# Ten warm-up matmuls ahead of the first product instead of twelve behind it

## The chip, the cores and the metric

The kernel runs on one core of a Trainium2 chip. The metric is the device time of one execution in microseconds. Three executions before the change took 557.80, 556.19 and 556.86 us; the median is 556.86 us.

## The reference

Three layers follow one another on 14336 tokens (4 sequences of 3584) with 192 features.

```python
# 1. dynamic convolution: softmax over 7 taps per token and head, weighted sum of the last 7 tokens
w = softmax(weight_gen, axis=-1)                       # (4, 3584, 8, 7)
out = einsum('bshk,bskhg->bshg', w, x_unf)             # 8 heads of 24 features
# 2. soft mixture of experts with 8 x 4 slots
logits = x @ phi                                       # (14336, 32)
slot_input = softmax(logits, axis=0).T @ x             # (32, 192)
slot_out[e] = relu(slot_input[e] @ w1[e]) @ w2[e]      # 8 experts, 192 -> 1024 -> 192
x = softmax(logits, axis=1) @ slot_out
# 3. hard mixture: one expert per token by argmax, scaled by its probability and an output gate
out[mask] = gate_w * sigmoid(x @ w_output_gate)[e] * (relu(x[mask] @ w1[e]) @ w2[e])
```

All of it is in float32.

## The kernel before, in words

The kernel writes one program for each engine by hand and orders them by semaphores. Tokens lie 112 to a partition. The first stage, to about 180 us, walks over them in 14 chunks of 8 tokens per partition (1536 columns). The two expert layers follow, the last as 28 blocks of 512 tokens.

In a chunk of the first stage VectorE (DVE) makes five tap products, one per tap, each 128x1536 (line 1012): x shifted by a token, times that tap's weight. Each signals `tap`, the fifth `last_tap`. GpSimd (POOL) makes the other two products (line 417) and adds them (line 428), which signals `pool_add`. TensorE adds up by transposing: a term is 12 transposes of 128x128 blocks of one product into three PSUM banks (line 687, `add_term`); there are five terms for DVE's products and one, `pool_term`, for GpSimd's sum. Each term waits for its own product. The last term's transposes signal `x_ps` after each four, and ScalarE (ACT) then copies one bank to `xcT` (line 507). From xcT TensorE makes the logits (line 729, 16 matmuls), ACT copies them to `logT` (line 523), and DVE takes their maximum (line 1017, `chunk_max`) before it goes on with products 3 and 4 of the next chunk. TensorE also turns xcT back (line 718) and sums the slots (line 755).

On TensorE's queue, step c holds: `pool_term` of chunk c-1, `slot_sums` of c-2, `logits` of c-1, terms 0 and 1 of c, two turns back of c-1, term 2 of c, two more turns back, the logits' rows of c-1 and terms 3 and 4 of c. In step 0 that leaves the five terms alone, and step 1 begins with the pool term of chunk 0. On DVE's queue, step c holds the products 0 to 2 of c, the maximum of c-1, the sums of the weights of c+1, and the products 3 and 4 of c.

Ahead of step 0 TensorE's queue has five waits and then the call of `keep_warm` (lines 793 to 798). `keep_warm(n, to)` issues n matmuls of the identity with itself, 256 columns wide, whose result nobody reads (line 736). Here they write to the bank that the logits use later. The waits are: `c_ready` 5 (GpSimd's constants, the identity among them), `rep_ready` 8 (eight small copies of ACT, lines 555 and 556), `ph_in` 64 (four loads of phi, issued by SyncE at lines 315 to 318), `one_set` 1 (GpSimd's last memset) and `tap` 1 (DVE's first product). The first term of chunk 0 waits for `tap` 1 as well (line 697).

SyncE issues the loads in order. The x of chunk c+2 waits until DVE and GpSimd are through with chunk c, since it takes the place of its x (lines 302, 303 and 311).

Of the kernel before, what the change touches and what calls it, by code (L numbers as in the profile page):

```python
# [58 lines left out]
def mixed_experts(nc, x, weight_gen, phi, s_w1, s_w2, w_gate, w_ogate, h_w1, h_w2, out):  # L59
# [19 lines left out]
    with ctx:  # L79
# [110 lines left out]
        p_logT, p_L = bank[6][:, 0:2 * P], bank[6][:, 0:2 * P]  # L190
# [8 lines left out]
        def sem(name):  # L199
            return ctx.enter_context(nc.semaphore(name))  # L200
# [9 lines left out]
        tap, last_tap = sem("tap"), sem("last_tap")  # L210
# [58 lines left out]
        def chunk_loop(eng, step):  # L269

            for c in range(4):
                step(c, c % 2)
            with eng.Fori(4, C - 3, 2) as c:
                step(c, 0)
                step(c + 1, 1)
            for c in range(C - 2, C + 1):
                step(c, c % 2)
# [404 lines left out]
        def _(pe):  # L682
# [50 lines left out]
            def keep_warm(n, to=bank[3]):  # L733

                for _ in range(n):
                    nc.tensor.matmul(to[:, 0:2 * P], ident[:, :], ident[:, :].unsqueeze(1).broadcast_to([P, 2, P]),  # L736
                                     start=True, stop=True)
# [53 lines left out]
                    nc.tensor.matmul(P_TOP, rep[:, :], neg_top[:, :], start=True, stop=True).then_inc(nt_ps, 1)  # L791

            pe.wait_ge(c_ready, 5)
            pe.wait_ge(rep_ready, 8)
            pe.wait_ge(ph_in, 64)
            pe.wait_ge(one_set, 1)
            pe.wait_ge(tap, 1)
            keep_warm(12, p_logT)
            chunk_loop(pe, step)


# [574 lines left out]
```

## Time and profile before

| what | value |
|---|---|
| median of three runs | 556.86 us |
| the profiled execution: its own time | 556.78 us |
| its span, first to last instruction | 555.0 us |
| mean granted TensorE clock | 0.996 |
| TensorE busy (share of the span) | 532.7 us (96%) |
| DVE, ACT, POOL busy | 441.3, 290.1, 168.6 us |
| chain that ended last, by engine | TensorE 92%, ACT 2%, DMA 2%, DVE 1% |

Times in the rows are microseconds from the span's start, unless marked ns. Engines are PE (TensorE's matmuls), PEld (its weight loads), DVE, ACT, POOL and SP; a q behind the name is the engine's instruction queue. L736 is line 736 of the kernel. "out<-in" are the program's tensors, buffer numbers left out, and xN the count. Matmuls overlap in the pipeline and their ends are modelled, so a stretch of busy PE is no measure of its rate; the spacing of the records is.

### The profile page before, as it was taken

To read this page: it belongs to the slowest core of one execution; us is meant where nothing else is said; L and a number is where in the kernel's file an instruction comes from. 1 tells how busy PE (TensorE), PEld (TensorE's weight loads), DVE (VectorE), ACT (ScalarE), POOL (GpSimd) and SP (SyncE) were. 2 spreads that over 40 slices of the span, in tenths; PEclk is the share of its full clock that TensorE was granted. 3 is DMA by queue.
4 is the path that set the end of the run, shared out by engine and by line. 5 is a ranking of instruction groups with operands and counts; after the bars stand their busy time and mean duration, and the time that the engine had idled before them with its cause. 6 is when DMAs were issued, how large, how long until landed. Compare 5 with 4: busy or idle time off the path is not lost.

```text
span 555.0 us, 13116 instructions
## 1 busy us (share of the span) xinstructions
PE 532.7 (96%) x4236; PEld 493.7 (89%) x4236; DVE 441.3 (80%) x956; ACT 290.1 (52%) x670; POOL 168.6 (30%) x105
## 2 busy tenths in 40 slices
PE   2999999999999998999999999999999999999995
PEld 1889998899988467999999999999999999999994
DVE  6789999999998635677788777787777777777875
ACT  2144544445444644555566555666555665555652
POOL 5968788888881243000000000000000000000000
PEclk9999999999999999999999999999999999999998
DMA  7545566765410903000001000001000001000011
GB/s 251 174 174 174 174 205 237 218 203 172 141 76 4 338 4 113 30 30 30 28 28 57 28 28 28 28 28 57 28 28 28 28 38 47 28 28 28 28 57 33
DMA packets 21028, 48.05 MB, mean 87 GB/s; under 512 B 2188, under 2 KB 13708, under 8 KB 19336
## 3 DMA queue, kind: packets, MB, share of 16 engines
q1 hardware_dynamic: 20880, 47.42, 25.4%
q10 hardware_dynamic: 120, 0.28, 0.2%
q8 instruction: 15, 0.25, 0.2%
q14 instruction: 13, 0.11, 0.1%
HBM read 36.68 MB, written 11.01 MB: 86 GB/s over the span
## 4 chain that ended last, share of the span: by engine, by line
PE 92%; ACT 2%; DMA 2%; DVE 1%; issue 1%; ACTq 0%; POOL 0%; SPq 0%; DVEq 0%; POOLq 0%
PE bank L911 30%; PE bank L687 19%; PE bank L913 14%; PE bank L898 10%; PE bank L718 3%; PE bank L729 3%; PE bank L870 3%; PE bank L736 2%; PE bank L889 2%; ACT xcT L507 2%; PE bank L755 1%; PE bank L819 1%; PE bank L840 1%; DMA x_raw<-in_x 1%; DMA w1e<-in_moe_w 1%
## 5 line engine op out<-in xcount | busy, mean ns | idle before, releaser
L911 PE MATMUL bank<-w2s,h_hi 128*128 128x384 f32 x896 | 266.3, 353 | 0.0
L913 PE MATMUL bank<-w2s,h_lo 128*128 128x192 f32 x896 | 224.3, 250 | 0.0
L1278 DVE SCALAR_TENSOR_TENSOR h_lo<-bank,h_hi 128x512 fp32r<-128x512 f32 x224 | 154.9, 692 | 43.6 <-ACT h_hi L633 36.2
L633 ACT ACTIVATE h_hi<-bank 128x512 fp32r<-128x512 f32 x224 | 135.6, 605 | 97.3 <-PE bank L898 94.0
L913 PEld LDWEIGHTS bank<-w2s,h_lo 128*128 128x128 f32 x896 | 170.4, 190 | 9.3
L911 PEld LDWEIGHTS bank<-w2s,h_hi 128*128 128x128 f32 x896 | 169.0, 189 | 0.2
L1012 DVE TENSOR_TENSOR prod<-x_raw,bank 128x1536 f32<-128x1536 f32 x70 | 119.8, 1745 | 1.1 <-DMA x_raw<-in_x 1.0
L687 PE MATMUL bank<-ident,prod 128*128 128x128 f32 x1020 | 118.6, 273 | 0.0
L687 PEld LDWEIGHTS bank<-ident,prod 128*128 128x128 f32 x1020 | 112.0, 141 | 5.5 <-issue 4.5
L440 POOL COPY c_tok<-c_hl 128x512 f32 (+1 forms) x28 | 17.1, 616 | 273.2 <-PE bank L870 266.0
L898 PE MATMUL bank<-cT,gs 128*128 128x512 f32 x224 | 94.5, 423 | 0.1
L417 POOL TENSOR_TENSOR prod<-x_raw,w_pool 128x1536 f32<-128x1536 f32 x28 | 79.3, 2833 | 26.6 <-DVE w_pool L997 19.6
L623 ACT ACTIVATE y_lo<-bank,coef 128x192 f32<-128x192 f32 x112 | 41.5, 425 | 29.6 <-PE bank L913 29.6
L1293 DVE SCALAR_TENSOR_TENSOR y_all<-bank,coef,y_lo 128x192 f32 (+1 forms) x84 | 29.9, 411 | 20.3 <-ACT y_lo L623 20.3
L428 POOL TENSOR_TENSOR prod<-prod 128x1536 f32<-128x1536 f32 x13 | 45.1, 3469 | 1.9
L507 ACT COPY xcT<-bank 128x512 f32<-128x512 f32 x42 | 21.9, 594 | 43.7 <-PE bank L687 43.7
L513 ACT COPY xc<-bank 128x384 f32<-128x384 f32 x56 | 24.1, 484 | 36.3 <-PE bank L718 36.2
L898 PEld LDWEIGHTS bank<-cT,gs 128*128 128x128 f32 x224 | 42.0, 188 | 0.5 <-DVE gs L1261 0.5
L736 PE MATMUL bank<-ident 128*128 128x256 f32 x60 | 17.3, 434 | 10.7 <-DVE prod L1012 10.7
L736 PEld LDWEIGHTS bank<-ident 128*128 128x128 f32 x60 | 12.2, 216 | 13.1 <-issue 11.3
L718 PE MATMUL bank<-ident,xcT 128*128 128x128 f32 x168 | 23.1, 274 | 0.2 <-ACT xc L513 0.2
L718 PEld LDWEIGHTS bank<-ident,xcT 128*128 128x128 f32 x168 | 19.1, 141 | 1.0 <-ACT xc L513 0.5
(131 smaller groups left out, 446.0 us busy)
## 6 DMA issues: line engine op xcount, KB each, us to landing
x_raw<-in_x SPq DMA_DIRECT2D x13, 1344.0 KB, 5.7
out<-y_all SPq DMA_DIRECT2D x27, 384.0 KB, 2.3
sw<-in_moe_w SPq DMA_DIRECT2D x8, 768.0 KB, 8.6
w_raw<-in_weight_gen SPq DMA_DIRECT2D x14, 224.0 KB, 7.9
sw2b<-in_moe_w SPq DMA_DIRECT2D x1, 3072.0 KB, 16.1
sw2a<-in_moe_w SPq DMA_DIRECT2D x2, 768.0 KB, 7.5
sw2b<-in_moe_w SPq DMA_DIRECT2D x1, 1536.0 KB, 8.2
x_raw<-in_x SPq DMA_DIRECT2D x1, 768.0 KB, 5.3
```

The source lines that it names most:

```text
L417: nc.gpsimd.tensor_tensor(prod[:, dst, :].rearrange("p (a g) -> p a g", g=G), xs, ws, ALU.mult).then_inc(pool_tap if k == KV else pool_las ...
L428: nc.gpsimd.tensor_tensor(prod[:, KV + par, :], prod[:, KV + par, :], prod[:, KV + 2, :], ALU.add).then_inc(pool_add, 1)
L623: nc.scalar.mul(y_lo[:, s, :], p_y[s][:, D:2 * D], coef[:, par, s:s + 1]).then_inc(ylo_sb, 1)
L633: nc.scalar.activation(h_hi[:, fc % 4, :], p_h[fc % 2][:, :], ACT.Relu).then_inc(hi_sb, 1)
L687: mm = nc.tensor.matmul(p_conv[n // 4][:, n % 4 * P:(n % 4 + 1) * P], prod[:, src, n * P:(n + 1) * P], ident[:, :], start=(first and n % 4 ...
L718: mm = nc.tensor.transpose(p_back[i % 2][:, r * P:(r + 1) * P], xcT[:, n * P:(n + 1) * P], ident[:, :])
L736: nc.tensor.matmul(to[:, 0:2 * P], ident[:, :], ident[:, :].unsqueeze(1).broadcast_to([P, 2, P]), start=True, stop=True)
L898: nc.tensor.matmul(p_h[fc % 2][:, :], gs[:, fc * P:(fc + 1) * P], cT[:, par, :], start=True, stop=True).then_inc(h_ps, 1)
L911: nc.tensor.matmul(p_y[s][:, 0:2 * D], h_hi[:, fc % 4, s * P:(s + 1) * P], w2s[:, fc, :], start=(fc == 0), stop=False)
L913: mm = nc.tensor.matmul(p_y[s][:, D:2 * D], h_lo[:, fc % 4, s * P:(s + 1) * P], w2s[:, fc, 0:D], start=False, stop=(fc == FC - 1))
L1012: nc.vector.tensor_tensor(prod[:, k, :].rearrange("p (a g) -> p a g", g=G), xs, ws, ALU.mult).then_inc(tap if k < KV - 1 else last_tap, 1)
L1278: nc.vector.scalar_tensor_tensor(h_lo[:, fc % 4, :], p_h[fc % 2][:, :], 0.0, h_hi[:, fc % 4, :].bitcast(F32), ALU.max, ALU.subtract).then_ ...
```

## The change

The call of `keep_warm` moves up, to behind the first of the five waits, with 10 matmuls in place of 12. The wait for `tap` at this place goes. The other three waits stand behind the warm-up now.

```diff
             pe.wait_ge(c_ready, 5)
+            keep_warm(10, p_logT)
             pe.wait_ge(rep_ready, 8)
             pe.wait_ge(ph_in, 64)
             pe.wait_ge(one_set, 1)
-            pe.wait_ge(tap, 1)
-            keep_warm(12, p_logT)
             chunk_loop(pe, step)
```

## Rows read from the trace of the kernel before

**Rows 1.** The page: busy time, share of the span and instructions of each engine.

```profile
PE 532.7 (96%) x4236; PEld 493.7 (89%) x4236; DVE 441.3 (80%) x956; ACT 290.1 (52%) x670; POOL 168.6 (30%) x105
```

**Rows 2.** Chain that ended last, 0 to 40 us: start, us, what.

```profile
8.82 1.76 DVE prod L1012
...
10.72 7.58 PE bank L736 x24
18.31 7.00 PE bank L687 x64
...
25.33 1.57 ACT xcT L507 x3
...
26.95 1.07 PE bank L729 x16
...
33.84 3.07 PE bank L687 x28
```

**Rows 3.** Line 736 by stretch: stretch, length, PE and PEld busy (count), clock, DMA, GB/s.

```profile
10.72:15.00 4.28, 4.28 (x10) 3.47 (x11) 1.00 0.39 134
```

**Rows 4.** Order of time, 0 to 35 us, all engines: start, us, engine, line, operation.

```profile
3.61 0.29 DVE L1128 TENSOR_REDUCE part<-ident 128x4 f32<-128x128 f32 x1 [2.49 <-POOL rank L396]
...
5.31 0.58 SPq L318 DMA_DIRECT2D phi_sb<-in_moe_phi  x1
...
7.03 0.21 ACT L556 COPY repT<-ident 32x32 f32<-32x32 f32 x1
...
18.84 0.35 SPq L311 DMA_DIRECT2D x_raw<-in_x  x1
```

**Rows 5.** Order of time of DVE, then two sums of POOL: chunks 0 to 3.

```profile
11.02 3.41 DVE L1012 TENSOR_TENSOR prod<-x_raw,bank 128x1536 f32<-128x1536 f32 x2
...
17.07 1.74 DVE L1012 TENSOR_TENSOR prod<-x_raw,bank 128x1536 f32<-128x1536 f32 x1
...
19.85 5.08 DVE L1012 TENSOR_TENSOR prod<-x_raw,bank 128x1536 f32<-128x1536 f32 x3
28.49 0.43 DVE L1017 TENSOR_REDUCE bank<-logT 128x1 f32<-128x256 f32 x1 [3.56 <-ACT logT L523]
...
29.63 1.74 DVE L1012 TENSOR_TENSOR prod<-x_raw,bank 128x1536 f32<-128x1536 f32 x1
...
31.76 1.74 DVE L1012 TENSOR_TENSOR prod<-x_raw,bank 128x1536 f32<-128x1536 f32 x1
...
40.26 0.43 DVE L1017 TENSOR_REDUCE bank<-logT 128x1 f32<-128x256 f32 x1 [0.65 <-ACT logT L523]
...
52.03 0.43 DVE L1017 TENSOR_REDUCE bank<-logT 128x1 f32<-128x256 f32 x1 [0.40 <-ACT logT L523]
...
15.55 3.46 POOL L428 TENSOR_TENSOR prod<-prod 128x1536 f32<-128x1536 f32 x1
...
25.85 3.45 POOL L428 TENSOR_TENSOR prod<-prod 128x1536 f32<-128x1536 f32 x1
```

**Rows 6.** Line 687, 18 to 27 us: duration in ns (min/median/max), first and last start.

```profile
L687 PE MATMUL bank<-ident,prod x72: 272/273/273, 18.1 to 25.9; 128*128 128x128 f32 x72
```

**Rows 7.** Busy time by stretch: PE, PEld, DVE, ACT, POOL (counts), clock, DMA, GB/s.

```profile
18.30:26.10 7.80, 7.80 (x73) 7.63 (x70) 6.63 (x7) 0.77 (x2) 7.52 (x5) 1.00 0.82 284
...
28.00:37.80 9.80, 9.80 (x95) 9.63 (x96) 9.28 (x11) 4.32 (x11) 5.23 (x4) 1.00 0.33 120
...
69.00:80.60 11.60, 11.60 (x123) 10.42 (x121) 11.56 (x15) 5.27 (x14) 10.01 (x4) 1.00 0.68 208
...
212.50:215.00 2.50, 1.35 (x7) 0.87 (x6) 0.00 (x0) 0.00 (x0) 0.00 (x0) 1.00 0.99 290
...
550.80:551.20 0.40, 0.00 (x0) 0.00 (x0) 0.00 (x0) 0.00 (x0) 0.00 (x0) 0.76 0.75 242
```

**Rows 8.** DMA issues of one kind: count, KB each, median us to landing.

```profile
x_raw<-in_x SPq DMA_DIRECT2D x13, 1344.0 KB, 5.7
...
phi_sb<-in_moe_phi SPq DMA_DIRECT2D x2, 16.0 KB, 4.5
```

## The prediction

> **What bounds the kernel now.** I began with the page: TensorE is busy in 96% of the span and DVE in 80% [rows 1]. A busy TensorE needn't be the bound, so next came the chain of work that ended last, in order of time, for the first 28 us [rows 2]. There the chain runs through the x transfer, the first product on VectorE (DVE), then 7.58 us of warm-up matmuls (line 736), then 7.00 us of transposes (line 687), the xcT evictions on ACT and the first logits. So the warm-up lies bare on the chain: the first product is ready at 10.57 us, and nobody transposes it before 18.31. Third, DVE's order of time [rows 5]: it doesn't wait for TensorE at all up to 24.93 and then stands still for 3.56 us until logT of chunk 0 comes at 28.49. Later in the stage a chunk takes 11.60 us, in which TensorE is busy for all 11.60 and DVE for up to 11.56 [rows 7]: two engines nearly level, TensorE just ahead.
>
> **The change, part by part.** *Where the warm-up goes.* It now waits only for c_ready to reach 5. A DVE instruction that waits for the same count starts at 3.61 [rows 4], so I put the first warm-up matmul at 3.65. One matmul leaves two records. Before, 10 of the 24 records fell in the first 4.28 us (0.428 us each) [rows 3] and the other 14 in the 3.1 us from 15.0 to the first transpose at 18.1 (0.22 each) [rows 2, 6]: half rate, then full rate, which is 1.2 and then 2.4 GHz. (The clock column says 1.00 there too; it shows no change that came before its first record, so the spacing is what tells.) Twenty records cost 4.28 + 10 x 0.22 = 6.5 us and end at 10.2, before the product's 10.57. Were all 20 at half rate they would end at 3.65 + 8.56 = 12.2.
>
> *The waits that now come behind it.* rep_ready is complete at 7.24 (last copy 7.03 + 0.21) and the last phi load, issued at 5.31 with 4.4 to 4.5 us to landing, is there at about 9.8 [rows 4, 8]. Both lie before 10.57. The removed wait for tap costs or saves nothing by itself: the first term waits for the same semaphore.
>
> *The first chunk's terms.* Transposes at full rate go at 7.00/64 = 0.109 us each, so a term of 12 takes 1.31. Before, all 72 ran in one piece. Now each term waits for its product. Product 0 ends at 10.57, products 1 and 2 by 14.43 (11.02 + 3.41), product 4 at 18.81, and GpSimd's sum at 19.01 [rows 2, 5]. So TensorE, which needs 1.31 per term, gets one in some 2.1 us, and keeps up. If the warm-up ended only at 12.2, terms 0 to 3 would run to 17.4, still ahead of product 4; the gap of some 0.8 us ahead of each term hides the delay. Term 4 starts about 0.15 behind its product, as the first matmul did [rows 2], at 18.96. It and the first four transposes of GpSimd's sum, which release the first xcT copy, are 16 transposes: 15 x 0.109 + 0.27 (the length of the last record [rows 6]) = 1.91, so 20.9 instead of 25.31. That is **4.4 us** earlier.
>
> *What is late next.* ACT's copies and the logits follow at once, and logT of chunk 0 would be there at 28.49 - 4.4 = 24.1. DVE, whose work up to 24.93 doesn't move, is then the later one: its maximum starts at 24.93 instead of 28.49, a gain of 3.56 only. What TensorE needs of it are products 3 and 4 of chunk 1, which move from 31.37 and 33.50 to 27.8 and 29.9 [rows 5]. TensorE reached these terms at 33.84 [rows 2] and 35.15; now at 29.4 and 30.7. So it has 1.6 and 0.8 us in hand, and keeps the 4.4. GpSimd's sum of chunk 1 ends at 29.30 as before [rows 5], and is wanted at 32.1. DVE makes up its lag in the idle time that it had: 0.65 us ahead of the next maximum and 0.40 ahead of the one after that [rows 5], which takes its gain to 4.2 and then to the full 4.4. The transfer of chunk 2's x doesn't move: issued at 18.84, median 5.7 us to landing, wanted by the products behind product 4 of chunk 1, so after 29.9 [rows 4, 5, 8]. Chunk 3's x is issued behind product 4 of chunk 1, so it moves with DVE.
>
> *The sum.* From chunk 3 on every issue hangs on a semaphore of this chain (the loads on products, the expert weights on the gate, the stores on rows), so the shift should go through to the end. The profiled execution took 556.78 us (span 555.0 and 1.8 around it), within 0.1 of the median of the three runs, 556.86. 556.78 - 4.4 = **552.4**. The two matmuls left out count for nothing beyond that, since the early warm-up is hidden.
>
> *A rule that speaks against the change.* Transposes alone kept the clock so far: in 18.3 to 26.1 and in 28.0 to 37.8 TensorE ran practically nothing else, at 1.00 and at 0.10 to 0.11 us each [rows 7]. The Trainium skill ("TensorE: Matmul & The Clock Gate", Part 4: PE-mode transpose) says that the full clock doesn't engage for transposes. By that rule the clock would fall between the warm-up and the first logits, and the time would be that of rival 3, 558.3 or more, instead of 552.4; the stretches named disagree with it as far as unbroken transposes go.
>
> **The rivals.** *1. DVE takes the bound.* If its lag weren't made up, the gain would be the 3.56 us that it can start its maximum earlier: 556.78 - 3.56 = 553.2. For it: DVE is within 0.04 us of TensorE in the fuller chunks [rows 7]. Against it: the two idle pieces of 0.65 and 0.40 [rows 5], and the hand of 0.8 us at term 4. I count it with the forecast, a tenth.
>
> *2. The clock falls in part of chunk 0 and rises again.* TensorE is busy for only 1.31 of about 2 us from 10.7 to 18.9, and the trace has no such stretch for transposes. The thinnest stretch of its kind that kept 1.00, in a row of other matmuls, is 212.5 to 215 with 1.35 of 2.5 us busy [rows 7]. At the end of the kernel the engine was empty when the clock fell, in 550.8 to 551.2 (mean 0.76 [rows 7]); the gaps here are under 1 us. At half rate a term takes 2.62 us. If the fall comes at term 2 (14.6), the first copy is released at 14.6 + 40 x 0.219 = 23.4, a gain of 1.9; if the lower clock then also holds through the logits, 1.07 more is lost: 554.9 to 556.0.
>
> *3. Slower: the clock falls at once and is won back only by a new warm-up.* Six terms at half rate are bound by TensorE, not by products: the first copy is released at 10.72 + 64 x 0.219 = 24.7, 0.6 before today's, and the kernel has no warm-up left. If it takes another 4.28 us at half rate from there, as in the warm-up [rows 3], half of that, 2.1, is lost: 556.78 - 0.6 + 2.1 = 558.3. It decides as soon as the half rate lasts more than 1.2 us beyond chunk 0. If transposes could hold the clock but never raise it, a chunk would cost up to another 11.6 us, and 13 of them 150: 707. For it: no row shows the clock rise under transposes. Against it: the unbroken stretches at 1.00.
>
> *4. The change doesn't do what it says.* If the warm-up is worthless by 10.6 (the clock gone already), that is rival 3. If it is late for a reason that I don't see, say a code load, it may end at 13.7 (18.96 less four terms) at no cost, so a start up to 7 is covered. No separate price.
>
> **How the numbers follow.** Forecast, with rival 1: 0.74, between 551.6 and 553.4 (the runs before lay within 0.9 of their median). Rival 2: 0.13, 553.4 to 556. Rival 3: 0.09, most of it at 557 to 560 and about 0.02 far above. The rest, 0.04, is a gain lost for a reason not seen, within 0.3%. The range of 551.3 to 555.2 holds the first case and two thirds of rival 2, some 0.82. Faster by over 0.3%, that is under 555.2 (about what a measurement of this kernel can tell from no change): 0.74 + 0.08 = 0.82. Slower by over 0.3%, above 558.5: 0.07. Within: 0.11.
>
> **What would show it.** Line 736's first record near 3.65 and its 20th ended by 12.2; 12 transposes behind each product, spaced 0.109; the first xcT copy at 20.9; DVE's idle time before its first maximum gone; later chunks earlier by 4.4 and DVE idle less than 0.4 us before the third maximum; the same 11.60 per chunk. Transposes spaced 0.219 anywhere in chunk 0, or a clock under 1.00 before 26 us, show rivals 2 and 3. If chunk 3 starts only 3.6 earlier, it is rival 1. The forecast is wrong if the transposes of chunk 0 end within 1.5 us of today's, or if a later transfer is waited for that wasn't before.

## The result, and the profile after

The changed kernel took 552.25 us (median of 4 runs, 551.94 to 552.63), the kernel before 556.53 beside it (4 runs). The ratio is 0.9923, 95% interval 0.9908 to 0.9938: faster by 4.3 us. The prediction was 552.4, with a gain of 4.4. The profiled execution took 552.63 us, span 550.8, against 556.78 and 555.0: 4.15 and 4.2 less. Line numbers behind 798 are one lower than before. How near the time came to the forecast is in part luck: the median of the kernel before was 556.53, 557.73 and 557.93 us in the three rounds of runs of this document, so the ratio is the safer measure.

On the page, the row of busy times answers to [rows 1]. TensorE is busy 0.5 us longer than before although it runs 4 records fewer. What shrank is its idle time, from 22.3 us (555.0 - 532.7) to 17.6 (550.8 - 533.2).

```profile
PE 533.2 (97%) x4232; PEld 493.0 (90%) x4232; DVE 441.2 (80%) x956; ACT 289.5 (53%) x670; POOL 168.5 (31%) x105
```

The chain that ended last, from 0 to 45 us (start, us, what), answers to [rows 2]:

```profile
3.34 5.79 DMA x_raw<-in_x
...
10.88 0.61 DVE rw L981
11.50 3.32 DVE prod L1011 x2
14.82 0.60 DVE bank L986
15.43 1.65 DVE prod L1011
17.08 0.48 DVE bank L990
17.55 1.66 DVE prod L1011
19.21 0.04 issue
19.26 1.98 PE bank L687 x16
21.24 0.02 issue
21.26 1.57 ACT xcT L507 x3
22.84 0.04 issue
22.88 1.07 PE bank L729 x16
...
29.78 3.07 PE bank L687 x28
```

The warm-up has left the chain, and 48 of the 64 transposes with it. In their place stand DVE's products and three small DVE instructions between them; TensorE enters only behind product 4, with the 16 transposes of the sum. The first xcT copy starts at 21.26 instead of 25.33.

The order of time from 0 to 42 us shows where the warm-up and the terms lie now, and DVE's maxima and product 4 of chunk 1 (28.50), which answer to [rows 3, 5]; the last line is from the same view of DVE, further on:

```profile
3.62 7.03 PE L736 MATMUL bank<-ident 128*128 128x256 f32 x20 [3.62 <-POOL rank L396]
...
11.12 1.50 PE L687 MATMUL bank<-ident,prod 128*128 128x128 f32 x12 [0.47 <-DVE prod L1011]
13.21 3.19 PE L687 MATMUL bank<-ident,prod 128*128 128x128 f32 x24 [0.60 <-DVE prod L1011]
17.14 1.53 PE L687 MATMUL bank<-ident,prod 128*128 128x128 f32 x12 [0.73 <-DVE prod L1011]
19.26 2.84 PE L687 MATMUL bank<-ident,prod 128*128 128x128 f32 x24 [0.60 <-DVE prod L1011]
...
25.23 0.42 DVE L1016 TENSOR_REDUCE bank<-logT 128x1 f32<-128x256 f32 x1
...
28.50 1.74 DVE L1011 TENSOR_TENSOR prod<-x_raw,bank 128x1536 f32<-128x1536 f32 x1
...
36.26 0.42 DVE L1016 TENSOR_REDUCE bank<-logT 128x1 f32<-128x256 f32 x1
...
47.97 0.43 DVE L1016 TENSOR_REDUCE bank<-logT 128x1 f32<-128x256 f32 x1 [0.34 <-ACT logT L523]
```

Four of the five terms of DVE's products wait 0.47 to 0.73 us and then run in some 1.5. The third shares a row with the second, 3.19 us for both, so it waits less than 0.2. The last row holds term 4 and GpSimd's sum, which come without a gap. DVE no longer waits for logT at its first two maxima, and 0.34 us at the third.

The shift holds to the end of the stage. The logits of chunks 12 and 13 start on the chain, before and after:

```profile
166.91 1.07 PE bank L729 x16
179.99 1.07 PE bank L729 x16
```

```profile
162.84 1.07 PE bank L729 x16
175.93 1.07 PE bank L729 x16
```

That is 4.07 and 4.06 us, the same as at the first copy (25.33 - 21.26 = 4.07) 140 us earlier.

### The profile page after: what moved, and what is told of

Same layout as the page of the kernel before. It is cut to its first block, busy times and chain, and to the rows that moved or that the text cites. A ratio compares the mean times of both kernels' runs of the same rounds, so it can differ in the third digit from the quotient of the medians.

```text
span 550.8 us, 13108 instructions
## 1 busy us (share of the span) xinstructions
PE 533.2 (97%) x4232; PEld 493.0 (90%) x4232; DVE 441.2 (80%) x956; ACT 289.5 (53%) x670; POOL 168.5 (31%) x105
## 4 chain that ended last, share of the span: by engine, by line
PE 90%; DVE 3%; ACT 2%; DMA 2%; issue 1%; ACTq 0%; POOL 0%; SPq 0%; DVEq 0%; POOLq 0%
PE bank L910 31%; PE bank L687 19%; PE bank L912 14%; PE bank L897 10%; PE bank L718 3%; PE bank L729 3%; PE bank L869 3%; PE bank L888 2%; ACT xcT L507 2%; PE bank L755 1%; PE bank L818 1%; DVE prod L1011 1%; DMA x_raw<-in_x 1%; PE bank L839 1%; DMA w1e<-in_moe_w 1%
## 5 line engine op out<-in xcount | busy, mean ns | idle before, releaser
L869 PE MATMUL bank<-ident,c_tok 128*128 128x128 f32 x112 | 18.2, 285 | 0.0
## 6 DMA issues: line engine op xcount, KB each, us to landing
sw2b<-in_moe_w SPq DMA_DIRECT2D x1, 3072.0 KB, 16.2
```

The lines of the kernel that those rows point to most:

```text
L869: mm = nc.tensor.transpose(p_cT[:, s * P:(s + 1) * P], v, ident[:, :])
```

## The experiments

The best measure of the mechanism within a profile is the time from the start of DVE's first product, which waits for a transfer, to the start of the first xcT copy. Times of this table are from each kernel's profiled execution; ratios are to the kernel before, timed in turn with it.

| kernel | product 0 | first copy | between | ratio (95%) |
|---|---|---|---|---|
| before | 8.82 | 25.33 | 16.51 | 1 |
| changed | 9.21 | 21.26 | 12.05 | 0.9923 (0.9908 to 0.9938) |
| e1, 10 late | 8.84 | 24.77 | 15.93 | 0.9984 (0.9974 to 0.9994) |
| e2, none | 8.86 | 20.92 | 12.06 | 0.9928 (0.9914 to 0.9942) |
| e3, 18 early | 9.07 | 21.12 | 12.05 | 0.9927 (0.9913 to 0.9941) |
| e4, 26 early | 8.62 | 25.19 | 16.57 | 0.9968 (0.9957 to 0.9978) |
| e5, reorder | 8.91 | 19.91 | 11.00 | 0.9908 (0.9892 to 0.9923) |
| e6, reorder, none | 9.36 | 20.36 | 11.00 | 0.9903 (0.9888 to 0.9918) |
| e7, changed again | 8.93 | 20.98 | 12.05 | 0.9918 (0.9905 to 0.9932) |

**e1: is it the place or the count?** The kernel before with

```diff
-            keep_warm(12, p_logT)
+            keep_warm(10, p_logT)
```

> The kernel before with 10 instead of 12 warm-up matmuls, still behind the first product. Theory (the gain is the warm-up's place): only two matmuls at the full clock are saved, four records of 0.22 us, so 0.9 us less than before, about 555.6. Rival (the count of matmuls, not the place, makes the gain): 4.3 us less, about 552.2.

Measured: 0.9984, which is 0.9 us less (0.0016 x 557.7), with 0.3 to 1.5 in the interval. In the profile the warm-up is 0.58 shorter (7.00 us for 7.58). So the count is worth about what the theory said, and 4.3 us by the count, as the rival had it, is ruled out. The rest of the gain, some 3.4 us, is the place.

**e2: what is the early warm-up itself worth?** The changed kernel with

```diff
-            keep_warm(10, p_logT)
```

> The changed kernel without any warm-up: TensorE starts cold with the first term. Theory (transposes raise the clock as other matmuls do, after about 4.3 us of half rate): half rate from 11.1 to about 15.4, spacing 0.219, hidden by the wait for the later products; same time as the changed kernel, 552.2 to 553. Rival A (the clock needs unbroken work to rise, so it comes only in the long row of chunk 1): first xcT copy some 4 us later, 556 to 559. Rival B (transposes never raise it): up to 23 us per chunk, about 700.

Measured: 0.9928, the same as the changed kernel within the intervals. The early warm-up is worth nothing that these times show. Line 687 in e2, by stretch (count, busy us, mean ns of one, idle before it), first 12.5 to 15 us, then 17 to 19:

```profile
L687 PE MATMUL bank<-ident,prod 128*128 128x128 f32 x13 | 3.0, 421 | 0.0
L687 PE MATMUL bank<-ident,prod 128*128 128x128 f32 x19 | 2.5, 276 | 0.0
```

One transpose lasts about 421 ns up to 16.2 us and 272 or 273 ns from 16.3 on, and the spacing goes from 0.21 us to 0.109: half rate, then full rate, with nothing but transposes on the engine since 10.77. The theory had the rise at about 15.4. The clock column reads 1.00 throughout, as it did in [rows 3], so only the durations and the spacing show it. In the changed kernel the same transposes ran at full rate from the start (min/median/max in ns, 10 to 23 us):

```profile
L687 PE MATMUL bank<-ident,prod x72: 272/273/329, 11.1 to 21.8; 128*128 128x128 f32 x72
```

And the chain of e2: the slow start makes 48 transposes last 8.14 us instead of 48 x 0.109 = 5.25, and they end at 18.90, when product 4 is just there.

```profile
10.77 8.14 PE bank L687 x48
18.90 0.01 issue
18.91 1.98 PE bank L687 x16
```

Product 4 ends at 18.85 (17.11 + 1.74). So the pace of DVE's products hides a cold start entirely, in this execution with nothing to spare.

**e3 and e4: how much delay do the later products cover?** The changed kernel with `keep_warm(18, p_logT)` and `keep_warm(26, p_logT)`.

> The changed kernel with 18 early matmuls instead of 10: 36 records, 4.28 us at half rate and 26 of 0.22, so the warm-up ends near 13.6, 2.5 us behind the first product. Theory (TensorE has about 0.8 us in hand per term and all delay up to some 14 us is hidden): the same as the changed kernel, 552.2, with a first xcT copy at the same time behind product 4. Rival (every us of warm-up behind the first product is paid): 2.5 us more, 554.8.

> The changed kernel with 26 early matmuls: 52 records, the warm-up ends near 17.1, beyond what the later products cover. Theory: terms 0 to 4 and four more transposes then run in one row, 64 x 0.109 = 7.0, to 24.3 instead of 21.24, so 3.1 us slower than the changed kernel, about 555.3. Rival (every us behind the first product is paid): 6 us more, 558.3. Rival (the stage doesn't hang on chunk 0's terms at all): 552.2.

e3 measured 0.9927, the same as the changed kernel. Its order of time on TensorE:

```profile
3.62 9.59 PE L736 MATMUL bank<-ident 128*128 128x256 f32 x36 [3.62 <-POOL rank L396]
13.04 5.48 PE L687 MATMUL bank<-ident,prod 128*128 128x128 f32 x48
19.12 2.84 PE L687 MATMUL bank<-ident,prod 128*128 128x128 f32 x24 [0.59 <-DVE prod L1011]
```

The first four terms start 2.2 us behind product 0 (9.07 + 1.75 = 10.82), run in one row, and TensorE still waits 0.59 us for product 4. The distance of 12.05 is that of the changed kernel.

e4 measured 0.9968: 1.8 us faster than before, some 2.5 slower than the changed kernel, where 3.1 were expected and 6 by the rival. Its chain has no product in it; TensorE is the bound from 3.62 on:

```profile
3.62 14.54 PE bank L736 x52
18.16 7.00 PE bank L687 x64
```

This execution was the slowest of the seven of e4, and its warm-up took 14.54 us against 13.5 worked out from the rows of before: its records ran at half rate (635 ns each) up to about 9.8 us, where those of e3 did so up to about 6.7 and those of the changed kernel up to about 8.5. A late warm-up is free up to an end that lies between 13.0 and 18.2 and costs from there on; the sum with product 4 put the point at 13.7, which these two runs bracket but do not fix.

**e5 and e6: does chunk 0 now hang on DVE?** In step 0 of DVE's queue, with the early warm-up (e5) and without (e6):

```diff
-                if live(c + 1):
+                if live(c + 1) and not start:
                     w_sums(c + 1, 1 - par)
...
-                if live(c + 1):
+                if live(c + 1) and not start:
                     w_recip(c + 1)
                 if live(c):
                     product(c, par, 4)
+                if start:
+                    w_sums(c + 1, 1 - par)
+                    w_recip(c + 1)
```

> The changed kernel, and in step 0 DVE makes the weight sums and reciprocals of chunk 1 (0.60 and 0.48 us on the chain between the products) behind product 4 instead of ahead of products 3 and 4. Theory (chunk 0 now hangs on DVE's products, not on TensorE): product 4 ends 1.08 us earlier and so does the first xcT copy, 20.2 instead of 21.3 for the same x landing. DVE's own work up to its first maximum stays as long, so products 3 and 4 of chunk 1 don't move, and TensorE loses about 0.4 of it there: 0.7 to 1.1 us less than the changed kernel, about 0.990 to 0.991 of the kernel before. Rival (the early warm-up or the clock still sets chunk 0): no change of the first copy, 0.9925.

> The same reorder, without any warm-up. Without it TensorE ran its first 48 transposes in one row of 8.14 us, of which the last ended just as product 4 came. Theory (the cold start was hidden by the wait for product 4 with nothing to spare): the first copy stays where the run without warm-up had it, 20.9 for an x landing of 8.8, so the reorder is worth nothing here and the early warm-up is worth about 0.7 to 1.0 us: 0.9925 of the kernel before. Rival (warm-up is worthless wherever it stands): the same time as the reorder with warm-up.

In e5 the distance is 11.00, 1.05 less than 12.05: the 1.08 of the two DVE instructions. Chunk 0 does hang on DVE. But most of it is given back in chunk 1. TensorE's order of time in e5, then its terms 3 and 4 and GpSimd's sum in e7, then product 4 of chunk 1 on DVE in e5 and in e7:

```profile
28.26 1.47 PE L687 MATMUL bank<-ident,prod 128*128 128x128 f32 x12
30.27 2.84 PE L687 MATMUL bank<-ident,prod 128*128 128x128 f32 x24 [0.54 <-DVE prod L1011]
29.33 4.09 PE L687 MATMUL bank<-ident,prod 128*128 128x128 f32 x36
28.48 1.74 DVE L1011 TENSOR_TENSOR prod<-x_raw,bank 128x1536 f32<-128x1536 f32 x1
28.21 1.74 DVE L1011 TENSOR_TENSOR prod<-x_raw,bank 128x1536 f32<-128x1536 f32 x1
```

Term 3 starts at 28.26 and ends its 12 transposes at 29.57; term 4 then waits 0.54 us for product 4 of chunk 1. In e7 the same 36 transposes run in one row from 29.33, so there term 4 comes at 30.64: 0.37 are left of 1.07. The expectation had 0.7 left, because it took product 4 of chunk 1 to stay where it was. It ends at 30.22 in e5 and at 29.95 in e7, so 0.27 later, and TensorE had 0.64 in hand there in e7 (30.64, less 29.95 and the 0.05 that a term starts behind its product): 0.64 - 0.27 = 0.37. At the logits of chunk 12 the lead is 0.32 (162.24 against 162.56). The ratio of 0.9908 lies in the expected range, but that of e7, 0.9918, differs from it by less than their intervals, so that e5 beats the changed kernel isn't shown by the times; the trace gives it 0.3 us.

e6 came out otherwise than its theory said: 11.00 as well, and 0.9903. TensorE reached full rate earlier there than in e2, from about 14.9 us instead of 16.3, although its transposes began 0.5 later (11.27 for 10.77). Line 687 from 15 to 17 us (stretch, length, PE and PEld busy with counts, clock, DMA, GB/s), in e2 and in e6:

```profile
15.00:17.00 2.00, 2.00 (x15) 2.00 (x14) 1.00 0.00 0
15.00:17.00 2.00, 2.00 (x21) 2.00 (x19) 1.00 0.00 0
```

So e2's "nothing to spare" was that execution's, and the theory had taken it for the rule. The rival holds: the warm-up is worth nothing that shows in either order of DVE's queue.

**e7: the changed kernel again,** beside e5 and e6.

> The changed kernel itself once more, beside the two others on the same chip, to set them against it: 0.9925 of the kernel before, first xcT copy between 20.7 and 21.3 as the x transfer lands between 8.6 and 9.2.

0.9918 and a first copy at 20.98, for a product 0 at 8.93.

## Why the prediction was right, point by point

- **The warm-up on the chain.** Right: it was bare, and moving it took 4.5 us from the distance (16.51 - 12.05). That the two matmuls left out count for nothing beyond it was right as well: at the early place neither 18 matmuls (e3) nor none (e2) changes the time. Only at the old place are they worth something, 0.9 us (e1).
- **The early warm-up.** Start 3.62 for 3.65; the 20 records took 7.03 us instead of 6.5, since the half rate lasted to about 8.5 us, 4.9 from the start instead of 4.28. That it is hidden was right, and e3 shows how far. That it is needed, which the prediction took for granted in its fourth rival, was wrong (e2).
- **TensorE keeps up with the products.** Right: it waits 0.47 to 0.73 us for four of the five terms.
- **First copy at 20.9.** It came at 21.26, because the x transfer ended 0.39 later than in the profile of before (9.13 for 8.74). Product 0's start varies over 8.62 to 9.36 in the nine profiles and moves the first copy with it; from there on the distance was 12.05 against the 12.1 worked out (20.9 - 8.82). Two small terms offset each other in that sum: term 4 started 0.05 behind its product instead of 0.15, and the 16 transposes took 1.98 us instead of 1.91.
- **What is late next.** DVE's maximum, as said: at 25.23 with no idle time before it, at 36.26 again with none, and 0.34 of idle time at the third. TensorE came to term 4 of chunk 1 at 31.09 (29.78 + 1.31) and product 4 was ready at 30.24 (28.50 + 1.74): 0.85 us in hand, counted as the forecast counted its 0.8. That count is some 0.2 too high, because it takes the end of the transpose before, and the next one starts ahead of that; by the starts, e7 has 0.64. e5 shows that this margin is real: another 1.07 us in front use it up, and DVE then takes the bound at that place, as in rival 1.
- **The shift to the end.** Right: 4.07 at chunk 12, 4.2 in the span.
- **The clock, rivals 2 and 3.** They didn't occur. The changed kernel's transposes lasted 329 ns at most, in terms with gaps of up to 0.73 us. Rival 3's premise fell in e2: transposes alone raised the clock, from half rate (1.2 GHz) to full (2.4), while the wait for DVE's products hid it. Rival 3 priced a cold chunk 0 at 558.3; e2 begins it cold and costs nothing that shows, because the full rate came within the chunk, at 16.3. The Trainium skill's sentence ("TensorE: Matmul & The Clock Gate", Part 4: PE-mode transpose) that the full clock doesn't engage for transposes disagrees with e2 and e6, and for the float32 transposes of this kernel the measurement decides. I had given these rivals 0.22 together; that the clock had held through unbroken transposes was all the trace of before could say.

The change made the kernel faster because it takes the warm-up out of the chain, not because the clock is warm earlier: without any warm-up the time is the same.

## What to carry to other kernels

A warm-up that waits for the first data stands on the chain: here its 7.58 us cost 4.3 of the kernel's time. One that runs while the data comes costs nothing, and where the next work arrives more slowly than the engine takes it, none may do as well, which one run without it tells. Before a head start is counted to the end, look for the engine that is nearly level: here DVE's products lay some 0.6 us ahead of TensorE in chunk 1, and a further gain in front is passed on only up to such a margin.

## What I had not expected

In the profile of e3 the clock fell in the middle of the kernel. TensorE waited 1.75 us for the first expert weights, up to 210.73, and about 0.9 us behind the end of that wait the granted clock went from 1.00 to 0.50. The matmuls behind it ran at that level up to about 215. The first group of these matmuls, then TensorE by stretch (stretch, length, busy with count, clock, DMA, GB/s):

```profile
210.73 2.97 PE L922 MATMUL bank<-w1e,so 96*128 96x256 f32 x8 [1.75 <-DMA w1e<-in_moe_w]
210.00:212.00 2.00, 1.27 (x5) 0.90 1.03 284
212.00:214.00 2.00, 2.00 (x6) 0.50 0.53 179
214.00:216.00 2.00, 2.00 (x9) 0.75 0.00 0
```

In e5 TensorE waited even longer at the same place, 1.86 us, and the clock stayed at 1.00:

```profile
210.38 1.99 PE L922 MATMUL bank<-w1e,so 96*128 96x256 f32 x8 [1.86 <-DMA w1e<-in_moe_w]
210.00:212.00 2.00, 1.62 (x8) 1.00 1.08 298
212.00:214.00 2.00, 1.94 (x9) 1.00 0.34 113
```

This execution of e3 took 1.6 us longer than the profiled one of the changed kernel, all of it behind chunk 13. Not all of that is the clock: the weights' matmuls start 0.86 us later (209.87 in the changed kernel, whose wait was 0.75). From the first group of eight to the second then pass 3.62 us instead of 2.63, so the lower clock cost about 1.0 there.

So that wait is a place where the clock can fall; whether more of the matmuls at line 958 of the kernel before would keep it up there was not tried, nor is it shown that the wait made it fall. The wait itself was 0.75 to 1.86 us in the profiles of the changed kernel, e3, e5 and e7.
